# Weighted sum ahead of all transposes, and a tile's second exponential one slot later, in an attention stage with a three-bank PSUM ring

### What is the reference?

```python
batch, n_heads, seq, head_dim = (4, 8, 1152, 64)
q_pool = q.reshape(B, H, S // factor, factor, D).mean(axis=3)      # factor 2: 576 queries a head
scores = scale * np.matmul(q_pool, k.transpose(0, 1, 3, 2))
scores = scores - np.max(scores, axis=-1, keepdims=True)
attn = np.exp(scores)
attn = attn / (np.sum(attn, axis=-1, keepdims=True) + 1e-09)
return np.matmul(attn, v).astype(np.float32)
# then x @ w_in, h * cos(h), @ w_out; and a second layer with an ELU
```

### What does the change do?

The order of the ring's entries becomes weighted sum, all transposes of probabilities, input transposes. ScalarE takes the previous tile's second exponential first, then the current tile's first one, then its copies out of the ring. VectorE takes both drains, then the guard and the inverse of the previous tile, then its copies.

```diff
@@ entries(p, i)
-                return turned[:3] + summed + turned[3:] + prep
+                return summed + turned + prep
@@ ScalarE
                 def slot(p, i):
-                    mine = [e for e in entries(p, i) if e[0] == "p" and by_act(e)]
-                    for e in mine[:2]:
-                        turned_copy(e)
+                    n = p * SLOTS + i
+                    if 0 < n <= TILES and heads_of(n - 1) == 2:
+                        exps(n - 1, 1)
                     if exists(p):
-                        n = p * SLOTS + i
-                        for hd in range(heads_of(n)):
-                            exps(n, hd)
-                    for e in mine[2:]:
-                        turned_copy(e)
+                        exps(n, 0)
+                    for e in entries(p, i):
+                        if e[0] == "p" and by_act(e):
+                            turned_copy(e)
                     for e in entries(p, i):
                         if e[0] in ("k", "q"):
                             high(e)
@@ VectorE
                     if exists(p):
                         for hd in range(heads_of(n)):
                             drain(n, hd)
+                    if 0 < n <= TILES:
+                        guarded_sum(n - 1)
+                        inverse(n - 1)
                     for e in entries(p, i):
                         if e[0] == "o":
                             summed(e)
                         elif e[0] == "p" and not by_act(e):
                             turned_copy(e)
-                    if exists(p):
-                        guarded_sum(n)
-                        inverse(n)
```

### What does the profiler show before the change?

How to read it: one execution, slowest core, us unless ns; L and a number is a source line. 1 busy time by engine, 2 the same in 40 slices (tenths; PEclk the granted TensorE clock), 3 DMA queues, 4 the chain that set the end, 5 groups by cost and what they waited for, 6 DMA issues and landing times.

```text
span 1357.9 us, 22492 instructions
## 1 busy us (share of the span) xinstructions
PE 1311.6 (97%) x8288; PEld 1134.5 (84%) x8288; DVE 860.2 (63%) x1648; ACT 649.0 (48%) x1233; POOL 403.1 (30%) x421
## 2 busy tenths in 40 slices
PE   5999999999999997999999999998999999999998
PEld 4777777777777776889999999998999999999997
DVE  4777777777777765987767676798343434343433
ACT  4666666666666664553434343456322323222222
POOL 2443334443433434741111111276211111111110
PEclk9999999999999998999999999999999999999999
DMA  3322222222222102310000000033000000000000
GB/s 90 84 72 53 53 53 54 54 53 54 57 75 68 47 16 78 109 47 1 0 0 0 0 0 0 28 110 89 9 1 25 1 23 0 23 0 23 0 24 24
DMA packets 85902, 50.86 MB, mean 37 GB/s; under 512 B 40512, under 2 KB 75328, under 8 KB 85824
## 3 DMA queue, kind: packets, MB, share of 16 engines
q1 hardware_dynamic: 85824, 49.82, 13.8%
HBM read 45.09 MB, written 4.72 MB: 37 GB/s over the span
## 4 chain that ended last, share of the span: by engine, by line
PE 49%; DVE 9%; POOL 2%; issue 1%; ACT 1%; DMA 0%; POOLq 0%; ACTq 0%; DVEq 0%
PE y_ps L759 25%; PE h_ps L736 25%; DVE act_out L925 3%; DVE act_out L932 2%; POOL arg L710 1%; DVE act_out L918 1%; DVE arg L907 1%; DVE act_out L940 1%; DMA stage<-in_moe_w_out_dram 0%; DVE x_lo L900 0%; POOL w_out_lo L695 0%; ACT w_in_hi L870 0%; ACT act_out L826 0%; ACT L835 0%; ACT L829 0%
## 5 line engine op out<-in xcount | busy, mean ns | idle before, releaser
L311 POOL TENSOR_SCALAR probs<-probs,exp_inv 128x1152 f32<-128x1152 f32 x144 | 176.0, 1234 | 298.7 <-DVE exp_inv L490 298.7
L736 PE MATMUL h_ps<-x_hi,w_in_hi 128*128 128x384 f32 x768 | 259.4, 338 | 4.2 <-DVE x_lo L900 4.2
L736 PE MATMUL h_ps<-x_hi,w_in_lo 128*128 128x384 f32 x768 | 259.2, 338 | 0.0
L736 PE MATMUL h_ps<-x_lo,w_in_hi 128*128 128x384 f32 x768 | 258.7, 337 | 0.0
L498 DVE TENSOR_SCALAR_CACHE_REDUCE probs<-score_ps 128x1152 f32<-128x1152 f32 x144 | 190.4, 1356 | 62.0 <-PE score_ps L346 62.0
L843 ACT ACTIVATE g_hi<-act_out 128x384 fp32r<-128x384 f32 x192 | 100.8, 525 | 246.7 <-DVE act_out L940 206.3
L912 DVE TENSOR_SCALAR arg<-h_ps 128x384 f32<-128x384 f32 x96 | 53.5, 558 | 235.7 <-PE h_ps L736 235.7
L439 ACT ACTIVATE probs_t<-ring_ps 128x512 f32<-128x512 f32 (+2 forms) x240 | 115.7, 517 | 164.1 <-PE ring_ps L386 163.9
L455 ACT ACTIVATE probs<-probs,neg_max 128x1152 f32<-128x1152 f32 x144 | 179.6, 1255 | 8.6 <-DVE probs L498 8.6
L386 PEld LDWEIGHTS ring_ps<-ident,probs 128*128 128x128 f32 x1296 | 138.9, 141 | 46.0 <-issue 37.5
L386 PE MATMUL ring_ps<-ident,probs 128*128 128x128 f32 x1296 | 170.7, 279 | 0.2
(11 more groups left out here) (63 smaller groups left out, 2372.8 us busy)
## 6 DMA issues: line engine op xcount, KB each, us to landing
k_raw<-in_k_dram SPq DMA_DIRECT2D x32, 288.0 KB, 4.4
v_raw<-in_v_dram SPq DMA_DIRECT2D x32, 288.0 KB, 3.1
q_raw<-in_q_dram SPq DMA_DIRECT2D x32, 256.0 KB, 3.9
stage<-in_moe_w_in_dram SPq DMA_DIRECT2D x32, 256.0 KB, 3.0
stage<-in_moe_w_out_dram SPq DMA_DIRECT2D x32, 256.0 KB, 2.7
out_dram<-stage SPq DMA_DIRECT2D x12, 192.0 KB, 2.1
out_dram<-stage SPq DMA_DIRECT2D x12, 128.0 KB, 2.3
q_raw<-in_q_dram SPq DMA_DIRECT2D x32, 32.0 KB, 3.8
```

What stands on the lines that cost most here:

```text
L311: nc.gpsimd.tensor_scalar(probs[:, r, hd, :], probs[:, r, hd, :], exp_inv[:, r, hd:hd + 1], 1.0, ALU.mult, ALU.mult).then_inc(probs_made, 1)
L736: last = nc.tensor.matmul(h_ps[:, j % HR, 0:TB], w_in[w][:, c, j * P:(j + 1) * P], x_split[x][:, c, :], start=(i == 0), stop=(i == len(ste ...
```

### How fast was the old version?

| | before |
|---|---|
| time, median of 3 runs | 1359.62 us (1359.46 to 1359.93) |
| profiled execution's own time | 1359.71 us |
| its span | 1357.9 us |
| PE busy | 1311.6 us (97%) |
| DVE busy | 860.2 us (63%) |
| ACT busy | 649.0 us (48%) |
| POOL busy | 403.1 us (30%) |

### What did the forecast say?

TensorE was taken to set the pace until about 510 us, provided three ring banks are emptied in time. Added waits of 3.6 us per pair over 16 pairs give 58 us, plus signal delays: 1421 us, within 1396 to 1438.

### Faster or slower?

Slower: a run takes 4.9% more time than it did.

| | before | after |
|---|---|---|
| time, median | 1359.54 us (1357.22 to 1359.93) | 1426.03 us (1424.15 to 1428.09) |
| ratio | 1 | 1.0493, 95% interval 1.0474 to 1.0512 |
| span of the profiled execution | 1357.9 us | 1424.5 us |
| mean granted TensorE clock | 0.993 | 0.985 |
| first feed-forward matmul starts at | 521.8 us | 588.4 us |

A forecast was written before the change was run, and what follows sets the result against it.

The forecast's parts named there:

- the mixed-tile slot: Slot with one exponential, no weighted sum: ScalarE's first two bank copies wait for drain and exponential, delaying next scores +1.9 us.
- The two-head slots: VectorE copies the weighted sum's bank behind drains, guard and inverse; the third transpose group waits: +0.6 us, twice per pair.
- The other slots: Where the weighted sum has twenty matmuls, about +0.4 us; in the slot that transposes a mixed tile, +0.1 us.
- The sum: Per five-slot pair 1.9 + 2 x 0.6 + 0.4 + 0.1 = 3.6 us; 16 pairs give 58 us, signal delays a few more.
- The later inverse does not matter: GpSimd's earlier or later inverse has no effect, since its result is needed a whole slot afterwards.
- The other side: Rival: banks emptied in time, one transpose/weighted-sum switch less saves perhaps 0.2 us in each of 64 slots: 1347 us; faster 0.04.

### Why was the prediction right?

**What sets the end.** I said that TensorE sets the pace of the attention, and that it keeps it only while the three ring banks are emptied in time. That held. The kernel went from 1359.5 to 1426.0 us (predicted: 1421, within 1396 to 1438) with the busy times of all engines within 1.2% of what they were, and TensorE's waits in the steady part of the attention (100 to 480 us), of which there were none before, are all for a bank that ScalarE or VectorE had not copied out yet.

**The main cause, the mixed-tile slot: predicted +1.9 us, measured +1.85** (4.46 to 6.31). The change puts ScalarE's copies of the first two banks behind the current exponential, which waits for the drain (VectorE's pass over the scores), which waits for the scores. Two filled banks lie untouched while ScalarE idles, and TensorE stands still for 2.0 us in front of its fourth group of transposes. With only these two copies put back ahead of the exponential in that slot, and all else as in the change, the kernel took 1391.1 us: 35.0 of the 66.5 us. Of the 35, about 25 are the wait itself (1.64 us in 15 slots), 6 are five slots at half clock, which that run does not have, and most of the rest lies behind the last scores. The slots at half clock are not shown to be the wait's doing, for they were also missing with the wait kept and only the weighted sum copied ahead of guard and inverse.

**The two-head slots: predicted +0.6 us in each of two slots of a pair, measured +0.77.** The weighted sum's bank now precedes all transposes of its slot, but VectorE copies it behind both drains, the guard and the inverse. The third group of transposes waits 0.35 us for it, and the input transposes wait 0.22 us for that group's copy. With the copy put ahead of guard and inverse, and still behind both drains, these slots fell by 0.26 us. The rest of the 0.77 fits the new order by itself: alone, in the kernel before, it lengthened the first of these slots by 0.52 us (6.63 to 7.15). What the term lacked were the delays between an engine's end and the next one's start, three of them in the chain and about 0.46 us together; drains, guard, inverse and copy took about 0.17 us less than I had put, which hid a part. I had the input transposes starting 6.7 us into the slot, and they start at 6.96.

**The other slots: predicted +0.4 and +0.1, measured +0.29 and +0.05.** In both the weighted sum has twenty matmuls (2.65 us) in place of sixteen (2.16), which covers more of the drains; that this is the reason was not tested apart.

**The sum: predicted 3.6 us a pair, measured 3.74.** I took 16 such pairs, 58 us, and a few more for signals, 61 in all. The spans differ by 66.6 us. From the first to the last scores it is 61.6 us: 52.4 in fourteen regular pairs, 2.3 in the first pair and 0.5 in the last, and 6.4 in the five slots at half clock, which no term of mine held. From the last scores to the feed-forward layers another 5.2 us are lost; there the last pair's weighted sum waits for the late copies and then runs partly at half clock (3.85 us for sixteen matmuls that take 2.16 otherwise). So the slots' terms were close, and that the total came within 5 us is in part luck: sixteen full pairs were too many, and what no term held made up for it.

**The later inverse does not matter: right.** TensorE has no wait for a late inverse in the changed kernel. With the second exponential, guard and inverse one slot later, but the old ring order and ScalarE's copies ahead of the exponential, the kernel took 1363.7 us, 0.4% over the kernel before. Of these 4.5 us about 3 are 0.2 us in each mixed slot: TensorE waits there for a bank that VectorE copies behind guard and inverse, and not for probabilities that come late.

**What the prediction did not see.** The two halves of the change are not simply added. The new ring order alone, in the kernel before, took 1409.7 us; there the slot behind the one that transposes the mixed tile took 8.52 us instead of 6.63, because the weighted sum needs a copy that ScalarE makes behind two exponentials. With the second exponential deferred as well, as in the change, it takes 7.41 us. So its idea fits the new order; what spoils it is that in the mixed slot, which has no weighted sum to cover the time, the copies went behind the exponential as well (5.18 us with the order alone, 6.31 with both, 4.67 with both and the two copies put back).

**The other side.** One switch less between transposes and weighted sum in each of 64 slots was to give 1347 us if the banks came free in time. They did not, and a gain from the switch is not seen: the slot where the banks bind least, the one with nine transposes, went from 6.32 to 6.37 us.

### What carries over to other kernels?

Where several streams share a ring of PSUM banks, read a reordering by the ring: for each entry, ask who empties the bank three places ahead, and what stands before that copy in that engine's own order. A copy that frees a bank belongs ahead of an instruction that itself waits for a later result (here 1.64 us in each mixed slot), and the order has to be laid out for each kind of slot: what a long weighted sum covers in one slot is bare in the slot that has none. The ring cannot simply be made longer here, as five banks of scores and three of the ring take all there are by the Trainium skill (PSUM — Partial Sum Buffer, section Specifications (TRN2): eight banks in a partition); no run here shows that limit.

### What did the runs show of the hardware?

The granted clock fell to half in the middle of the attention, five times for 3 to 4 us in the profiled execution, each time right behind a mixed slot in which TensorE had stood still for 2.0 us; in one of them 2.40 us with TensorE busy for 1.03 were followed by 3.70 us at a mean clock of 0.54, and the slots behind took 1.2 to 1.4 us longer. A sixth came behind the last mixed slot. But the other ten mixed slots had the same 2.0 us of idle time and no fall behind it, and the changed kernel with the weighted sum copied ahead of guard and inverse has the same wait in every pair and shows no fall between 30 and 570 us. So an idle stretch as such does not decide it, and what does is open here. The whole microseconds inside such a stretch (256 to 258 us, for one) show a clock of 0.50, the lower of the two levels, 1.2 and 2.4 GHz. The Trainium skill (TensorE: Matmul & The Clock Gate, section Part 1: The HAM clock gate) has the same two states; this trace agrees, with 0.50 in the windows inside the stretches and 1.00 outside them.
